# Where a row maximum stands among the first bit reads, and where a token tile's last step stands in the tail of the expert layer

## The edit

In the first nine steps, `row_max(0, 0)` on VectorE stands in step 5 instead of step 7, ahead of the bit read of that step; `row_max(1, 1)` stays. In the tail, `combine(0, 3)` issues its first operation, then both low parts of the tail (`tail_low`), then its second operation. On TensorE, the mark products of both slot tiles stand ahead of the identity products of the fourth token tile, which now end each bank. The first mark product of a bank is cut into 384 and 128 columns.

```diff
--- before.py
+++ after.py
@@ -976,7 +976,7 @@
                     first_lo(0)
                 if s < 8:
                     first_lo(s + 1)
-                if s == 7:
+                if s == 5:
                     row_max(0, 0)
                 if s < 8:
                     bits(s, s % 6, s // 6, s // 6)
@@ -1242,6 +1242,8 @@
                     dve.wait_ge(got[j % 2], 32 * (GROUP // 2 * gr + j // 2 - 1))
                     dve.wait_ge(x2t_sem, t - 1)
                 V.tensor_scalar(dst, rows_of[0], gate_w[:, 0, t:t + 1], None, ALU.mult).then_inc(first_sem, 1)
+                if gr == 0 and j == GROUP - 1:
+                    tail_low()
                 dve.wait_ge(first_sem, t + 1)
                 V.scalar_tensor_tensor(dst, rows_of[1], gate_w[:, 1, t:t + 1], dst, ALU.mult, ALU.add).then_inc(x2_sem, 1)
 
@@ -1250,12 +1252,14 @@
                 V.tensor_tensor(x2_part(gr, 1, j), x2t_ps[:].rearrange("p (c q) -> p c q", q=P), x2_part(gr, 0, j).bitcast(F32),
                                 ALU.subtract).then_inc(x2lo_sem, 1)
 
+            def tail_low():
+                for b in range(2):
+                    dve.wait_ge(tail_hi_sem, b + 1)
+                    V.scalar_tensor_tensor(xt_lo[:, b, :], y_ps[:, b, :], tail_gate[:, b:b + 1], xt_hi[:, b, :].bitcast(F32),
+                                           ALU.mult, ALU.subtract).then_inc(tail_lo_sem, 1)
+
             for j in range(GROUP):
                 combine(0, j)
-            for b in range(2):
-                dve.wait_ge(tail_hi_sem, b + 1)
-                V.scalar_tensor_tensor(xt_lo[:, b, :], y_ps[:, b, :], tail_gate[:, b:b + 1], xt_hi[:, b, :].bitcast(F32),
-                                       ALU.mult, ALU.subtract).then_inc(tail_lo_sem, 1)
             for c in range(DC):
                 dve.wait_ge(x2hi_sem, c + 1)
                 V.tensor_tensor(x2_part(0, 1)[:, c, :], d_ps[:, c, :], x2_part(0, 0)[:, c, :].bitcast(F32), ALU.subtract).then_inc(x2lo_sem, 1)
@@ -1580,19 +1584,24 @@
             over_tiles(pe, step, lambda: turn_tail(0), lambda: turn_tail(1))
 
 
-            for j in range(GROUP):
+            def row_sums_of(j):
                 pe.wait_ge(x2_sem, j + 1)
                 for c in range(DC):
-                    T.matmul(d_ps[:, c, j * P:(j + 1) * P], first_got(j, 0)[:, c * P:(c + 1) * P], ident[:], start=j == 0, stop=False)
+                    last = T.matmul(d_ps[:, c, j * P:(j + 1) * P], first_got(j, 0)[:, c * P:(c + 1) * P], ident[:], start=j == 0, stop=j == GROUP - 1)
+                    if j == GROUP - 1:
+                        last.then_inc(x2t_sem, 1)
+
+            for j in range(GROUP - 1):
+                row_sums_of(j)
             for b in range(2):
                 pe.wait_ge(tail_hi_sem, b + 1)
                 for c in range(DC):
-                    T.matmul(d_ps[:, c, :], xt_hi[:, b, c * P:(c + 1) * P], tail_hot[:, b, :], start=False, stop=False)
+                    for cols in (slice(0, BANK - P), slice(BANK - P, BANK)) if b == 0 else (slice(0, BANK),):
+                        T.matmul(d_ps[:, c, cols], xt_hi[:, b, c * P:(c + 1) * P], tail_hot[:, b, cols], start=False, stop=False)
                 pe.wait_ge(tail_lo_sem, b + 1)
                 for c in range(DC):
-                    last = T.matmul(d_ps[:, c, :], xt_lo[:, b, c * P:(c + 1) * P], tail_hot[:, b, :], start=False, stop=b == 1)
-                    if b == 1:
-                        last.then_inc(x2t_sem, 1)
+                    T.matmul(d_ps[:, c, :], xt_lo[:, b, c * P:(c + 1) * P], tail_hot[:, b, :], start=False, stop=False)
+            row_sums_of(GROUP - 1)
 
             def turn_x2(gr, j):
                 t = GROUP * gr + j
```

## What the kernel has to compute

```python
def _attn_ref(q, k, v, proj):                      # B, H, S, D = 2, 8, 768, 64; proj is 64 x 6
    q_bits = (np.einsum('bhsd,dk->bhsk', q, proj) > 0).astype(np.int64)
    k_bits = (np.einsum('bhsd,dk->bhsk', k, proj) > 0).astype(np.int64)
    ...
    mask = q_bucket[:, :, :, None] == k_bucket[:, :, None, :]
    scores = np.where(mask, scale * np.matmul(q, k.transpose(0, 1, 3, 2)), -1000000000.0)
    ...                                            # softmax of a row
    return np.matmul(attn, v)

def _moe_ref(x, w_gate, w_noise, noise, w1, w2):   # x 1536 x 512, 8 experts, F = 1024
    ...                                            # top2, top2_w: two experts of a token, softmaxed
    for e in range(E):
        for k in range(2):
            mask = top2[:, k] == e
            h = np.maximum(x[mask] @ w1[e], 0.0)
            out[mask] += top2_w[mask, k, None] * (h @ w2[e])
    return out

def _moe2_ref(x, w_in, w_out):                     # d_ff = 2048
    h = x @ w_in
    g = h - np.tanh(h)
    return g @ w_out
```

## Baseline

| what | before |
|---|---|
| median of 3 runs | 943.98 us (943.9 to 944.6) |
| time of the profiled execution | 943.84 us |
| span of the profiled execution | 942.1 us |
| mean granted TensorE clock over the span | 0.993 |
| PE busy | 913.9 us, 97% |
| POOL busy | 505.8 us, 54% |
| DVE busy | 442.5 us, 47% |
| ACT busy | 363.7 us, 39% |
| VectorE's row maximum (L929), mean of 96 | 958 ns |
| chain of waits, PE's share | 89% |

### Profiler output for the unedited kernel

One profiled execution on the slowest core, in us unless ns is written; L12 is line 12 of the kernel. 1 busy time (PEld: TensorE's weight loads), 2 busy tenths in 40 slices (PEclk: granted clock), 3 DMA queues, 4 the chain that ended last, 5 costly groups with the idle time before them and its releaser, 6 DMA issues.

```text
span 942.1 us, 16640 instructions
## 1 busy us (share of the span) xinstructions
PE 913.9 (97%) x5139; PEld 757.5 (80%) x5140; DVE 442.5 (47%) x868; ACT 363.7 (39%) x795; POOL 505.8 (54%) x633
## 2 busy tenths in 40 slices
PE   5999999999999999999999999998899999999998
PEld 4888888878776788888888888887788888888886
DVE  5788888878886735311222222222633332432222
ACT  3677777787766322221122222221222222222222
POOL 5556778877771499779849191968981000000000
PEclk9899999999999999999999999999999999999999
DMA  9442233442200557686744243336331010001001
GB/s 202 133 85 43 50 78 88 126 113 45 51 11 34 191 200 254 216 306 214 272 134 169 87 160 109 134 128 230 117 96 56 22 46 23 23 1 46 0 1 45
DMA packets 102292, 102.19 MB, mean 108 GB/s; under 512 B 69712, under 2 KB 69712, under 8 KB 101712
## 3 DMA queue, kind: packets, MB, share of 16 engines
q1 hardware_dynamic: 90400, 73.27, 25.9%
q0 software_dynamic: 4480, 14.68, 5.0%
q10 hardware_dynamic: 7344, 13.37, 4.0%
HBM read 78.50 MB, written 22.81 MB: 108 GB/s over the span
## 4 chain that ended last, share of the span: by engine, by line
PE 89%; DVE 4%; POOL 2%; issue 2%; ACT 1%; DMA 0%; POOLq 0%; ACTq 0%; DVEq 0%
PE o_ps L1386 7%; PE sc_ps L1338 7%; PE pt_ps L1375 6%; PE h_ps L1461 5%; PE h_ps L1463 5%; PE h_ps L1462 5%; PE y_ps L1500 5%; PE y_ps L1502 5%; PE y_ps L1501 5%; PE d_ps L1641 5%; PE d_ps L1643 5%; PE d_ps L1642 5%; PE g_ps L1618 4%; PE g_ps L1620 4%; PE g_ps L1619 4%; PE prep_ps L1326 2%
## 5 line engine op out<-in xcount | busy, mean ns | idle before, releaser
L595 POOL TENSOR_TENSOR w<-w_raw,w 128x1024 fp32r<-128x1024 f32 x72 | 172.9, 2401 | 6.0
L1109 DVE TENSOR_TENSOR ht_lo<-ht_ps,ht_hi 128x512 fp32r<-128x512 f32 x56 | 36.2, 686 | 210.3 <-ACT ht_hi L832 210.3
L509 POOL TENSOR_SCALAR w<-w_raw 128x1024 fp32r<-128x1024 f32 (+1 forms) x88 | 87.7, 997 | 71.1 <-PE y_ps L1502 63.6
L749 ACT ACTIVATE probs<-sc_ps,stats 128x768 f32<-128x768 f32 x96 | 95.4, 994 | 19.5 <-DVE stats L931 18.8
L929 DVE TENSOR_REDUCE one_max<-sc_ps 128x1 f32<-128x768 f32 x96 | 91.9, 958 | 7.8 <-PE sc_ps L1338 5.0
L1375 PE MATMUL pt_ps<-ident,probs 128*128 128x128 f32 x576 | 88.6, 277 | 2.3 <-DVE turned_p L957 1.2
L1461 PE MATMUL h_ps<-w,xt_hi 128*128 (+1 forms) x224 | 90.2, 403 | 0.6 <-issue 0.6
L837 ACT ACTIVATE y_sb<-y_ps 128x512 f32<-128x512 f32 x28 | 16.7, 598 | 191.7 <-PE y_ps L1502 191.7
L1500 PE MATMUL y_ps<-w,ht_hi 128*128 (+1 forms) x224 | 88.2, 394 | 2.6 <-DVE ht_lo L1109 2.5
L1338 PE MATMUL sc_ps<-k,q 128*128 128x384 f32 x384 | 85.3, 344 | 3.3 <-ACT probs L749 3.1
L1502 PE MATMUL y_ps<-w,ht_lo 128*128 (+1 forms) x224 | 87.9, 392 | 0.0
(11 more groups left out here) (242 smaller groups left out, 1824.4 us busy)
## 6 DMA issues: line engine op xcount, KB each, us to landing
w_raw<-in_moe_w SPq DMA_DIRECT2D x32, 1024.0 KB, 5.2
y_slots<-y_sb ACTq DMA_DIRECT2D x28, 256.0 KB, 2.0
x_slots<-x_sb SPq DMA_DIRECT2D x27, 256.0 KB, 3.1
k_in<-in_k SPq DMA_DIRECT2D x32, 192.0 KB, 3.1
q_in<-in_q SPq DMA_DIRECT2D x32, 192.0 KB, 3.8
xg<-x_slots ACTq DMA_DIRECT2D x23, 256.0 KB, 3.4
w_raw<-in_moe_w_in SPq DMA_DIRECT2D x4, 1024.0 KB, 4.7
w_raw<-in_moe_w_out SPq DMA_DIRECT2D x4, 1024.0 KB, 5.3
```

Source lines behind the costliest of these rows:

```text
L595: G.tensor_tensor(lo, src, hi.bitcast(F32), ALU.subtract).then_inc(w_sem, 1)
```

## Measured

Run time stayed within half a per cent, down by 0.47%.

| what | before | after |
|---|---|---|
| median | 943.98 us (942.68 to 944.60, 7 runs) | 940.25 us (936.98 to 940.58, 7 runs) |
| ratio of times | | 0.9953, 95% interval 0.9940 to 0.9966 |
| profiled execution: time, span | 943.84 us, 942.1 us | 940.55 us, 938.8 us |
| mean granted TensorE clock of the profiled execution | 0.993 | 0.998 |
| DVE busy | 442.5 us | 455.3 us |

A forecast was written before the change was run, and what follows sets the result against it. The prediction took TensorE, busy 97% of the span, to bound the kernel in both places. From 943.98 us it took off 2.2 us for the tail and 0.3 us for the start, giving 941.5 us, range 939.0 to 942.7.

The forecast's parts named there:

- two terms: Tail: mark products fill TensorE's 2.29 us idle, gain 2.2 us; start: earlier row maximum, gain 0.3 us.
- The direction: Whole kernel: faster by over 0.2% at chance 0.72, within 0.2% at 0.25, slower by over 0.2% at 0.03.
- The step that failed at the start: Start: exponentials come 0.5 us earlier, but 0.3 us stays, as the half clock rises later by itself.
- Kept clock: Start: if the moved work kept TensorE's clock up, 2 to 3 us more would go; no chance given.
- The 0.5 us: Start: first exponentials begin at about 19.6 instead of 20.14 us.
- not by 1.65: Start: VectorE's other work, with the second scores and last copy of a turned tile, moves back by 1.65 us.
- The step that failed in the tail: Tail: low parts take VectorE 1.40 us; its last operation, seemingly waiting for GpSimd, still ends near 666.6 us.
- The feared way to a slower kernel: Tail: VectorE's last operation meets GpSimd's next pass, ends 2 us later; start loses 1 us: 944.5 us; no chance given.
- The step that the tail's gain would stay: Behind the tail: TensorE is the limit and GpSimd's weights and gathers are ahead of need, so 2.1 to 2.2 us stays.

The follow-up runs named there:

- changed, again: The full change run once more with no edit, against the kernel before: 938.42 us (6 runs) against 943.40 us (17 runs), ratio 0.9950.

## Review

### Why the prediction was right in its total and wrong in its two terms

The forecast was 941.5 us (939.0 to 942.7); the kernel took 940.25 us, 3.7 us less than the 943.98 us before, and 5.0 us less in a second comparison (938.42 against 943.40 us). The direction held. So did the range in the first comparison; the second median lies 0.6 us below it. The way there did not hold: the start was to give 0.3 us and the tail 2.2 us, and the traces of the two kernels show over 3 us at the start and 0.2 us in the tail. That the total came within 1.3 us is luck: one miss made the tail's gain too large, the other the start's too small.

**The main cause is TensorE's clock.** Before, TensorE paused for 3.15 us ahead of the third scores, and its granted clock fell to half, 1.2 GHz, for 10.24 us, although it was busy for nearly all of them. With the row maximum two steps earlier the pause broke in two (0.31 and 0.58 us with products of 1.5 us in between in one trace of the changed kernel, 1.2 and 0.8 us in the other), and in five traces with that move the clock was at half for 0, 0, 3.4, 3.4 and 3.4 us there.

How much it falls depends also on when the clock first rose, which the durations of the first products show. Where it rose at about 13 us the kernel before had 10.24 us and three kernels with the move 3.4 us; where it rose at about 18.5 us a kernel without the move (the reordered tail alone) had 6.83 us and the changed kernel none.

The kernel before with nothing but dummy turns (products whose result nothing uses) in that pause, so with the exponentials no earlier, kept the full clock and went from the first to the last exponential in 275.0 us instead of 278.4 us. That prices a microsecond at half clock at 0.33 us; against the reordered tail alone, which began alike and took 277.3 us with 6.83 us at half clock, the price is 0.34 us. A straight line through the executions of one kernel, time over time at half clock, gives 0.30 to 0.40 us.

Over all executions the kernel before spent 11.1 to 12.8 us at half clock and the changed one 4.1 to 4.3 us; at that price it is 2.3 to 2.8 us of the 3.7 to 5.0 us. That sum is an estimate, as the price is that of the start: in the three traces with a fall near 316 us GpSimd's first operation of the tail came 360.9 to 361.0 us after the last exponential, in the other five 359.5 to 360.0 us, and a fall at 651 to 655 us did not delay it. Executions of both kernels at the same clock of 0.996 differ by only 1.6 to 2.4 us.

The spans of three traces, cut at the same points, in us:

| stretch | before | changed | changed, again |
|---|---|---|---|
| start to first exponential | 20.1 | 18.9 | 18.8 |
| first to last exponential | 278.4 | 275.7 | 276.2 |
| to GpSimd's first weight operation of the tail | 360.0 | 360.9 | 359.5 |
| to the first bank read | 12.3 | 12.1 | 12.1 |
| to the end | 271.3 | 271.3 | 271.3 |

So attention became 2.2 to 2.7 us shorter with less time at half clock, 1.3 us came from the earlier exponentials (0.1 to 0.2 us of it from inputs that happened to arrive earlier, as TensorE's first product starts at 6.43 and 6.31 us and not at 6.51), and 0.2 us from the new tail. The third row holds the chance of each execution: the changed kernel's first trace has the fall near 316 us.

The Trainium skill, "TensorE: Matmul & The Clock Gate", Part 1, says that the clock follows how busy the engine has lately been and that the monitor runs free of the kernel, so that the same kernel meets it at another phase each time. The traces agree: two of the changed kernel have 0 and 3.42 us at half clock at the start, with the first rise at about 18.5 and 13 us, and its executions spread from 936.6 to 941.7 us.

**The step that failed at the start** was that "the granted clock is at half just then and rises later by itself", so that only 0.3 of 0.5 us would stay. Kept clock was named as a possibility worth 2 to 3 us and left out of the sum; the price was right, the case was not the unlikely one. The 0.5 us were too small too: the exponentials came 1.28 us earlier. VectorE's other work moved back by 1.07 us (from 16.99 to 18.06 us) and not by 1.65, since the small operation behind the maximum took 0.17 us in its new place, not 0.69.

**The step that failed in the tail** was that the low parts fit in while GpSimd's pass runs, since only VectorE's last operation on a tile would wait for GpSimd. The first operation waits as well. (The trace of the kernel before held the sign: that operation took 1.26 us beside a shorter GpSimd operation of 1.48 us.) It took 0.47 to 0.49 us where it ran free, and 2.57 and 2.58 us where it began 0.38 us after the start of a pass of 2.67 us. In all three traces with the new order and whole GpSimd passes it lost that race, so the low parts stood behind it, TensorE waited 0.9 us for them, and the first bank was read 4.26 to 4.29 us after the pass had ended. In the old order that was 4.77 and 4.82 us, and 5.31 us in the trace that fell into the same race.

The pass itself also grew, from 2.39 to 2.68 us. From GpSimd's first operation of the tail on, the new order took 12.1 us, and the old one 12.3 and 12.4 us, or 13.1 us where it lost the race. So the new order is worth 0.2 to 1.0 us, not 2.1 to 2.2 us. Only against the trace whose old tail also lost the clock (13.8 us, with the row maximum alone moved) is it 1.7 us. With the reordered tail alone the kernel took 942.82 us against 943.94 us, 1.1 us less. With the changed kernel's two GpSimd passes cut to 64 columns the same stretch took 10.2 us, so this contention bounds it.

The Trainium skill, "SBUF — State Buffer", "Who interferes with whom", has it that a VectorE operation with two SBUF inputs, or a tensor_scalar in a two-port mode, contends with GpSimd, and the later one is blocked until the other ends. The two forms here, 2.57 us and 2.7 us long against 0.49 and 0.75 us, agree. One row of the changed kernel does not agree on the order: an operation of two SBUF inputs that began 0.47 us ahead of GpSimd's (654.99 against 655.46 us) took 2.09 us instead of 0.75 us and ended 0.55 us behind it. And GpSimd's pass grew as well, so the measured cost is on both sides.

The feared way to a slower kernel was that VectorE's last operation would meet GpSimd's next pass, and that later bit reads would cost the start 1 us. It did not come: that operation took 0.73 us and ended before GpSimd's next one began, and the exponentials came earlier. The step that the tail's gain would stay held: from the first bank read to the end it is 271.3 us in both kernels.

**What stays open.** The two halves alone gave 1.9 and 1.1 us, together 3.0, and both at once 3.7 and 5.0 us. The intervals (ratios 0.9970 to 0.9996 and 0.9979 to 0.9999, against 0.9940 to 0.9966) don't exclude a plain sum. The mean clocks speak for more than a sum: the halves alone took 3.6 and 1.3 us off the time at half clock, both at once 7.0 to 8.5 us. One trace suggests an interaction: with the row maximum alone TensorE reached the tail early, paused 2.76 us and lost its clock, which the new order of the tail avoids. With that pause filled by dummy turns the ratio was 0.9984 against 0.9983 without, so this is argued, not shown. That the moved row maximum saves 6.8 us at half clock in either kind of start rests on three traces and one. At the mean clock of 0.996 the kernel with the row maximum alone took 941.5 us (6 executions), no less than the kernel before beside it (941.5 us, 3 executions), so the 1.3 us of the earlier exponentials stand on traces and not on times. In two traces with the new tail TensorE also paused 1.2 and 1.3 us ahead of the first identity products for nothing that the profile shows; in a third it did not.

### What to carry to other kernels

Where TensorE pauses for 2 to 3 us in an otherwise busy stretch, look at the granted clock behind the pause before the pause is priced: here the 10 us at half clock behind one pause of 3.15 us cost about 3.4 us, and the earlier exponentials gave 1.3 us. An operation that is moved "into the time in which another engine waits" is worth only what the operations ahead of it in its queue let it have; check each of them, the first as well as the last, for the same contention. And when kernels differ by 0.3%, compare executions at the same mean clock as well as the medians, and traces cut at the same points; look at the durations of the first products too, as the clock's column may begin late.

### What the runs showed of the hardware that was not expected

- The clock stayed at half for 10.24 us in the kernel before, with TensorE busy 2.63 of 2.70, 2.43 of 3.00 and 3.40 of 3.40 us in the stretches from 21.3 to 30.4 us.
- TensorE's pause of 2.48 or 2.49 us for the last slot tile's low part stands in all eight traces; the clock fell behind it, for 3.41 us, in five and not in the other three. It also fell behind a pause of 2.76 us in the trace of the row maximum alone. Behind a pause of 2.29 us in the kernel before it did not fall, nor behind one of 2.1 us in the kernel with its first pause filled.
- The clock's first rise, read from the products' durations, came at about 13 us in four traces, at about 16.5 us in one and at about 18.5 us in three, with the same work ahead of it. The column of the granted clock reads 1.00 there.
- The half-clock stretches that were cut out came back elsewhere in single traces: the kernel with its first pause filled had one at 315.5 us where the trace of the kernel before had none.
- A VectorE operation of one SBUF tensor and a per-partition scalar waits for a GpSimd pass like one of two tensors, and the pass gets longer too, 2.67 instead of 2.39 us.
